# The 1/8 of attention's scores moved from q to the split of k, and work moved between DVE, ACT and POOL

**Profile.** The page is one execution under the profiler, slowest core; times in us unless marked ns, Lnnn a source line. Parts: engine busy times, 40 slices in busy tenths (PEclk is TensorE's granted clock), DMA queues, the critical chain, the costliest instruction groups (busy, mean ns, idle before and its releaser), DMA issues. The chain is left out here.

```text
span 831.5 us, 15711 instructions
## 1 busy us (share of the span) xinstructions
PE 734.3 (88%) x4201; PEld 607.0 (73%) x4202; DVE 479.3 (58%) x1154; ACT 384.1 (46%) x822; POOL 262.5 (32%) x240
## 2 busy tenths in 40 slices
PE   3798998989997899999999997199999989999981
PEld 2677777777776688888888875078888878888871
DVE  3888878888773667575766663635431155244213
ACT  2577777878772223223232441145433265445225
POOL 1667767677654222222213151000100001011002
PEclk9899999999999999999999998599999999999996
DMA  6453544435400030000000021557161048162500
GB/s 155 122 136 96 131 115 121 135 99 128 113 17 15 1 115 15 24 25 13 25 13 25 13 80 74 182 200 267 65 218 50 37 179 296 38 242 82 204 21 9
DMA packets 33956, 80.97 MB, mean 97 GB/s; under 512 B 4785, under 2 KB 8881, under 8 KB 33905
## 3 DMA queue, kind: packets, MB, share of 16 engines
q1 hardware_dynamic: 29808, 69.58, 27.3%
q0 software_dynamic: 3520, 9.74, 3.1%
q10 hardware_dynamic: 576, 1.06, 0.3%
HBM read 68.51 MB, written 13.69 MB: 99 GB/s over the span
## 5 line engine op out<-in xcount | busy, mean ns | idle before, releaser
L1336 POOL DMA_INDIRECT out<-moe_y,moe_token x25 | 28.4, 1138 | 276.7 <-ACT moe_y L1365 276.2
L299 ACT CAST att_pt_hi<-att_t_ps 128x512 fp32r<-128x512 f32 (+2 forms) x128 | 58.3, 482 | 56.8 <-PE att_t_ps L521 49.3
L1422 DVE TENSOR_TENSOR moe_ht_lo<-moe_ht_ps,moe_ht_hi 128x1024 fp32r<-128x1024 f32 x25 | 30.6, 1222 | 88.7 <-ACT moe_ht_hi L1359 88.7
L381 DVE TENSOR_REDUCE att_neg_max<-att_s_ps 128x1 f32<-128x512 f32 (+3 forms) x112 | 58.4, 545 | 35.0 <-PE att_s_ps L497 21.2
L1502 PE MATMUL moe_h_ps<-w_hi,moe_x_hi 128*128 x168 | 69.0, 410 | 4.3 <-DVE moe_x_lo L1418 2.2
L1533 PE MATMUL moe_y_ps<-w_hi,moe_ht_hi 128*128 x168 | 68.8, 409 | 2.2 <-DVE moe_ht_lo L1422 2.2
L388 DVE TENSOR_TENSOR att_pt_lo<-att_t_ps,att_pt_hi 128x512 fp32r<-128x512 f32 (+2 forms) x128 | 66.8, 541 | 1.8 <-ACT att_pt_hi L299 1.4
L530 PE MATMUL att_o_hi<-att_pt_hi,att_v_hi 128*64 128x320 f32 (+2 forms) x160 | 48.5, 303 | 21.6 <-DVE att_pt_lo L388 21.6
L1502 PE MATMUL moe_h_ps<-w_lo,moe_x_hi 128*128 x168 | 67.1, 399 | 0.0
L1533 PE MATMUL moe_y_ps<-w_lo,moe_ht_hi 128*128 x168 | 67.0, 399 | 0.0
L1502 PE MATMUL moe_h_ps<-w_hi,moe_x_lo 128*128 x168 | 66.9, 398 | 0.0
(11 more groups left out here) (237 smaller groups left out, 1981.6 us busy)
## 6 DMA issues: line engine op xcount, KB each, us to landing
w_raw<-in_w SPq DMA_DIRECT2D x64, 512.0 KB, 5.7
att_k_raw<-in_kT SPq DMA_DIRECT2D x32, 288.0 KB, 4.0
att_q_raw<-in_qT SPq DMA_DIRECT2D x32, 288.0 KB, 4.1
moe_x_row<-routed SPq DMA_DIRECT2D x25, 258.0 KB, 2.9
att_v_raw<-in_v SPq DMA_DIRECT2D x32, 160.0 KB, 3.0
att_w_raw<-in_w_in SPq DMA_DIRECT2D x8, 256.0 KB, 3.6
att_w_raw<-in_w_out SPq DMA_DIRECT2D x8, 256.0 KB, 3.1
routed<-ffn_padding SPq DMA_DIRECT2D x4, 258.0 KB, 3.6
```

The source lines that it names most:

```text
L299: done = nc.scalar.copy(dst(pt_hi), src)
L381: done = v.tensor_reduce(neg_max[:, b, c:c + 1], score[u][:, c0:c0 + min(P * (i + 1), SEQ)], AX_X, ALU.max, negate=True)
L1422: v.tensor_tensor(ht_lo[:, :], ht_ps[:, :], ht_hi[:, :].bitcast(F32), ALU.subtract).then_inc(ht_lo_ready, 1)
```

**Old kernel.**

| | before |
|---|---|
| median of 3 runs | 832.93 us (830.0 to 833.29) |
| profiled execution, its own time | 833.32 us |
| its span in the profile | 831.5 us |
| PE busy, share of the span | 734.3 us, 88% |
| DVE busy | 479.3 us, 58% |
| ACT busy | 384.1 us, 46% |
| POOL busy | 262.5 us, 32% |
| PE busy in 100 to 140 us (attention) | 36.50 of 40 us |
| DVE busy in 100 to 140 us | 32.66 of 40 us |
| ACT busy in 100 to 140 us | 30.66 of 40 us |
| POOL busy in 100 to 140 us | 27.16 of 40 us |

**Task.**

```python
# attention: B, H, S, D = 4, 8, 576, 64
scores = (1.0 / np.sqrt(D)) * np.matmul(q, k.transpose(0, 1, 3, 2))
scores = np.where(mask, scores, -1e9)         # blocks of 64, causal
attn = np.exp(scores - scores.max(-1, keepdims=True))
attn = attn / (attn.sum(-1, keepdims=True) + 1e-9)
x = np.matmul(attn, v)                        # -> 2304 tokens x 512
# dense layer, d_ff 1024
h = x @ w_in
solu = h * softmax(h)
x = (layer_norm(solu) * g_ln) @ w_out
# experts: 8, d_ff 1024, each token goes to the argmax of x @ w_gate
for e in range(8):
    ye = np.maximum(x[mask] @ w1[e], 0.0) @ w2[e]
    out[mask] = gate_w[mask, None] * eom[mask, e, None] * ye
```

**Modification.** Attention's factor 1/8 was applied to q by an operation of DVE of its own (`scale_q`). Now ACT multiplies by it when it makes the high part of k, and DVE multiplies by it in the operation that makes the low part of k, which POOL did before. DVE's low part of M1 now stands ahead of q's cast, and that of L0 ahead of `invert`. The cast of the weights' high part goes from DVE to POOL. ACT's high part of k goes from the end of the pass to its first third and is made one pass later, and POOL makes q's low part first in its pass. The order of q's and k's loads is swapped in the queue. In the experts' stage PE reads the row numbers of the last seven slots together, ahead of the last slots, and reads an expert's number and parity inside the branch only.

```diff
             def pair(p, b, chunk):
                 if has(p + 2):
-                    sp.wait_ge(k_split, p + 2)
-                    load_heads(k_raw, kT, p + 2, k_in)
+                    sp.wait_ge(q_split, p + 2)
+                    load_heads(q_raw, qT, p + 2, q_in)
...
-            def low_k(i, b):
-                pool.wait_ge(k_high, i + 1)
-                g.tensor_tensor(k_lo[:, b], k_raw[:, :].rearrange("p (h s) -> p h s", h=2),
-                                k_hi[:, b].bitcast(F32), ALU.subtract).then_inc(k_split, 1)
...
-            def low_weights(i, b, lo, c):
+            def split_weights(i, b, hi, lo, c, loaded):
+                wait_alone(pool, *loaded, walked)
+                g.tensor_copy(hi[:, bass.ds(c, 1), :], w_raw[:, b:b + 1, :]).then_inc(w_hi, 1)
                 pool.wait_ge(w_hi, i + 1)
...
-            def pair(p, b, lo, c):
+            def pair(p, b, *weights):
                 if has(p + 1):
-                    low_k(p + 1, 1 - b)
-                split_v(0, p)
-                if has(p + 1):
-                    pool.wait_ge(v_split[0], p + 1)
+                    if not is_first(p):
+                        pool.wait_ge(v_split[1], p)
                     low_q(p + 1, 1 - b)
                     pool.wait_ge(q_split, p + 2)
+                split_v(0, p)
                 if not is_first(p):
                     widen(p - 1, 1 - b)
-                low_weights(p, b, lo, c)
+                split_weights(p, b, *weights)
                 split_v(1, p)
...
             def high_k(i, b):
                 act.wait_ge(k_in, 32 * (i + 1))
-                nc.scalar.copy(k_hi[:, b], k_raw[:, :].rearrange("p (h s) -> p h s", h=2)).then_inc(k_high, 1)
+                nc.scalar.mul(k_hi[:, b], k_raw[:, :].rearrange("p (h s) -> p h s", h=2), HD ** -0.5).then_inc(k_high, 1)
...
                 if back:
                     copy_lo(0, p - 1)
+                if has(p + 1):
+                    high_k(p + 1, 1 - b)
                 high("M0", p, b)
...
                 exps("L0", p + 1, 1 - b)
-                if has(p + 2):
-                    high_k(p + 2, b)
...
-            def scale_q(i):
+            def high_q(i, b):
                 dve.wait_ge(q_in, 32 * (i + 1))
-                v.tensor_scalar(q_raw[:, :], q_raw[:, :], HD ** -0.5, None, ALU.mult).then_inc(q_scaled, 1)
-
-            def high_q(i, b):
-                dve.wait_ge(q_scaled, i + 1)
                 v.tensor_copy(q_st[:, b], q_raw[:, :].rearrange("p (h s) -> p h s", h=2)).then_inc(q_high, 1)
 
-            def high_weights(hi, c, b, sem_in, value):
-                dve.wait_ge(sem_in, value)
-                v.tensor_copy(hi[:, bass.ds(c, 1), :], w_raw[:, b:b + 1, :]).then_inc(w_hi, 1)
+            def low_k(i, b):
+                dve.wait_ge(k_high, i + 1)
+                v.scalar_tensor_tensor(out=k_lo[:, b], in0=k_raw[:, :].rearrange("p (h s) -> p h s", h=2), scalar=HD ** -0.5,
+                                       in1=k_hi[:, b].bitcast(F32), op0=ALU.mult, op1=ALU.subtract).then_inc(k_split, 1)
...
-            def pair(p, b, weights):
+            def pair(p, b):
                 back = not is_first(p)
                 row_max("D", p, b)
-                if has(p + 1):
-                    scale_q(p + 1)
                 if back:
                     low("M1", p - 1, 1 - b)
-                row_max("C", p, b)
                 if has(p + 1):
                     high_q(p + 1, 1 - b)
+                row_max("C", p, b)
+                low("L0", p, b)
                 if back:
                     invert(p - 1, 1 - b)
-                low("L0", p, b)
                 row_max("L1", p, b)
                 low("M0", p, b)
-                high_weights(*weights)
+                if has(p + 1):
+                    low_k(p + 1, 1 - b)
                 row_max("M1", p, b)
...
             def up(s, b):
-                row, e, par = row_of(s), read(pe, 0, s, E - 1), read(pe, 1, s, 1)
+                row = row_of(s)
 
                 def products():
+                    e, par = read(pe, 0, s, E - 1, row is None), read(pe, 1, s, 1, row is None)
                     if type(s) is int and s > TILES:
                         pe.wait_ge(relu_ready, s)
...
                 for k in range(UNROLL):
                     slot(UNROLL * i + k, k)
+            for s in range(TILES, SLOTS):
+                row_of(s)
             for s in range(UNROLL * whole, SLOTS):
                 slot(s, s % UNROLL, left=SLOTS - s)
```

More of the change, by code:

```diff
@@ L98, in attention @@
         consts = sem("consts")
-        q_scaled, q_high, k_high = sem("q_scaled"), sem("q_high"), sem("k_high")
+        q_high, k_high = sem("q_high"), sem("k_high")
         v_high = sem("v_high")
@@ L174, in pair @@
                 if has(p + 2):
-                    sp.wait_ge(q_split, p + 2)
-                    load_heads(q_raw, qT, p + 2, q_in)
+                    sp.wait_ge(k_split, p + 2)
+                    load_heads(k_raw, kT, p + 2, k_in)
                     sp.wait_ge(w_lo, p + 1)
@@ L241, in split_v @@
                 g.tensor_tensor(v_lo[:, h], raw, v_hi[:, h].bitcast(F32), ALU.subtract).then_inc(v_split[h], 1)
-            def low_weights(i, b, lo, c):
+            def split_weights(i, b, hi, lo, c, loaded):
+                wait_alone(pool, *loaded, walked)
+                g.tensor_copy(hi[:, bass.ds(c, 1), :], w_raw[:, b:b + 1, :]).then_inc(w_hi, 1)
                 pool.wait_ge(w_hi, i + 1)
-                g.tensor_tensor(lo[:, bass.ds(c, 1), :], w_raw[:, b:b + 1, :], win_or_out(lo)[:, bass.ds(c, 1), :].bitcast(F32),
+                g.tensor_tensor(lo[:, bass.ds(c, 1), :], w_raw[:, b:b + 1, :], hi[:, bass.ds(c, 1), :].bitcast(F32),
                                 ALU.subtract).then_inc(w_lo, 1)
-            def win_or_out(lo):
-                return win_hi if lo is win_lo else wout_hi
             def widen(p, b):
@@ L255, in widen @@
                 g.tensor_copy(inv_wide[:, :, :], row_inv[:, b, 0:8].unsqueeze(2).broadcast_to([P, 8, HD])).then_inc(widened, 1)
-            def pair(p, b, lo, c):
+            def pair(p, b, *weights):
                 if has(p + 1):
-                    low_k(p + 1, 1 - b)
-                split_v(0, p)
-                if has(p + 1):
-                    pool.wait_ge(v_split[0], p + 1)
+                    if not is_first(p):
+                        pool.wait_ge(v_split[1], p)
                     low_q(p + 1, 1 - b)
                     pool.wait_ge(q_split, p + 2)
+                split_v(0, p)
                 if not is_first(p):
                     widen(p - 1, 1 - b)
-                low_weights(p, b, lo, c)
+                split_weights(p, b, *weights)
                 split_v(1, p)
-            pair(0, 0, win_lo, 0)
-            pair(1, 1, win_lo, 1)
+            pair(0, 0, win_hi, win_lo, 0, (w_dma, 16))
+            pair(1, 1, win_hi, win_lo, 1, (w_dma, 32))
             with pool.Fori(1, FC // 2) as t:
                 for b in (0, 1):
-                    pair(2 * t + b, b, win_lo, 2 * t + b)
+                    pair(2 * t + b, b, win_hi, win_lo, 2 * t + b, (w_dma, 16 * (2 * t + b + 1)))
             with pool.Fori(FC // 2, FC - 1) as t:
                 for b in (0, 1):
-                    pair(2 * t + b, b, wout_lo, 2 * t + b - FC)
-            pair(LAST - 1, 0, wout_lo, FC - 2)
-            pair(LAST, 1, wout_lo, FC - 1)
+                    c = 2 * t + b - FC
+                    pair(2 * t + b, b, wout_hi, wout_lo, c, (g_scaled, c + 1))
+            pair(LAST - 1, 0, wout_hi, wout_lo, FC - 2, (g_scaled, FC - 1))
+            pair(LAST, 1, wout_hi, wout_lo, FC - 1, (g_scaled, FC))
             widen(LAST, 1)
@@ L343, in pair @@
                 exps("L0", p + 1, 1 - b)
-                if has(p + 2):
-                    high_k(p + 2, b)
             high_k(0, 0)
             exps("L0", 0, 0)
-            high_k(1, 1)
             act.wait_ge(g_in, 16)
@@ L446, in pair @@
                 low("L1", p, b)
-            scale_q(0)
             high_q(0, 0)
@@ L452, in _ @@
                             q_st[HD:P, 0].bitcast(F32), ALU.subtract).then_inc(q_split, 1)
-            dve.wait_ge(k_high, 1)
-            v.tensor_tensor(k_lo[:, 0], k_raw[:, :].rearrange("p (h s) -> p h s", h=2),
-                            k_hi[:, 0].bitcast(F32), ALU.subtract).then_inc(k_split, 1)
+            low_k(0, 0)
             row_max("L0", 0, 0)
             row_max("M0", 0, 0)
-            pair(0, 0, (win_hi, 0, 0, w_dma, 16))
-            pair(1, 1, (win_hi, 1, 1, w_dma, 32))
-            with dve.Fori(1, FC // 2) as t:
+            pair(0, 0)
+            pair(1, 1)
+            with dve.Fori(1, FC - 1) as t:
                 for b in (0, 1):
[L462 to L467, removed]
+                    pair(2 * t + b, b)
+            pair(LAST - 1, 0)
+            pair(LAST, 1)
             low("M1", LAST, 1)
@@ L1274, in experts, with read @@
         loaded = {}
-        def read(eng, what, slot, most):
```

(3 more changed lines are left out.)

**Predicted.** Attention was taken to be bound by PE's chain, its idle time nearly all one wait per pair. The sum was 832.9 - 16 (pairs) - 1 (start) - 1 (end) = 815 us, range 809 to 823 us.

**Effect.** Run time went down by 0.56%.

The changed kernel takes 828.27 us (median of 7 runs, 826.29 to 829.77), the kernel before in the same rounds 832.93 us (830.0 to 836.0): a ratio of 0.9944, with an interval of 0.9922 to 0.9967. That is 4.7 us, where 18 were forecast. The profiled execution of the changed kernel took 828.27 us, its span is 826.4 us.

The account below looks back on a forecast made before the run.

Parts of the forecast that it names:

- PE's wait for M1's low part: Attention, products with v of the second head: PE idles 1.5 us a pair; most of it goes once q's scaling goes.
- DVE's new low part of k: Attention, DVE's list: the operation gained is of the scaling's size, estimated at 1.5 us.
- PE waits for nothing behind it: Attention: the low part of k stands where PE is not yet waiting for anything behind it.
- 0.3 to 0.5 us a pair come back: Attention: new short waits, on ACT's high part of k ahead of M0's or on POOL's widening, return this much.
- the estimate of 1.1 us a pair: Attention: net saving a pair after the new short waits, over 15 pairs 16 us.
- POOL's widening of the inverse: Attention: one named place for the new short waits of 0.3 to 0.5 us a pair; if late, part of the 840 us case.
- the first scaling saves 1 us at the start: Start of the kernel: the first scaling of q, about 1 us, goes.
- the experts' stage saves 1 us: Unused slots at the end: half of 2.22 us ahead of PE's transposes, taken for PE's reads, is saved.
- The strongest way to the other side: Attention: DVE's low part of k or POOL's widening comes late, PE waits 2 us in 15 pairs, about 840 us; slower: 0.03.

**Why the prediction was right or wrong.**

**The main cause.** The gain in attention was made and given back in the same pair. The change takes 1.51 us of DVE's work (the scaling of q) from ahead of the low part that PE waited for, and that wait of 1.45 us a pair went: its line shows 16.0 us before and 0.3 us after, in 160 us of attention. But it also put the low part of L0 ahead of DVE's inversion of the row sums, and so the addition on 128x9 values fell into POOL's low part of q, which takes 2.65 us. DVE's addition was then held until POOL's operation ended, 1.66 us instead of 0.16, and everything behind it on DVE, above all the low part of k and that of D, came 1.5 us late. PE waited 0.67 us for the one and 0.76 us for the other. A pair took 14.82 us before and 14.88 us after. With DVE's inversion (the addition and the reciprocal) moved ahead of q's cast and nothing else changed, a pair took 13.84 us and the kernel 813.88 us, 19 us less than the kernel before; with the addition left out at its place, 13.83 us and 812.13 us. Conversely the same swap of the inversion and L0's low part in the kernel before, without any of the other changes, stretched the addition to 2.31 us and cost 15.8 us. That POOL's low part of q is the holder shows within each of these kernels: the last two of its 16 additions, at which POOL makes none, took 0.16 us. No run moved POOL's operation itself.

The 4.7 us that the kernel did gain lie outside the steady pairs. Attention's part alone took 2.7 us less than the kernel before and the experts' part alone 1.7 us less. How much of that is the change's own is open, since profiles of the same code with different granted clocks lie 2.4 to 2.5 us apart at the start of the experts' stage.

The Trainium skill, SBUF — State Buffer, section "Who interferes with whom", has the mechanism: VectorE (DVE) and GpSimd (POOL) share a pair of ports as an exclusive lock; "Whoever issues first gets the shared pair for the whole instruction; the other **fully blocks** (not throttle)", and copies, casts and `tensor_scalar` of VectorE may run in a mode that takes it. This case's traces agree: the addition, a TENSOR_SCALAR, ended 0.02 to 0.05 us after POOL's operation, both in the changed kernel, where it began some 1.04 us into that operation, and in the kernel before with the swap, where it began 0.38 us into it.

**Step by step.**

- That PE's wait for M1's low part costs 1.5 us a pair, and that the change removes it: right, as said. (A pair took 14.82 us in the kernel before, a little less than the 15 us that it was put at.)
- That DVE's new low part of k costs as much as the scaling did, 1.5 us: the number came out, 1.46 us, and 1.35 to 1.38 us in the kernels without the hold, but by luck. Half of the scaling's 1.51 us was a hold, as the next but one point says, while the new operation takes this long by itself: 1.36 us at the start of the changed kernel, where POOL was idle. That PE waits for nothing behind it was wrong in the changed kernel, where the hold made PE wait 0.67 us for k's low part, and right in the kernels without the hold.
- That 0.3 to 0.5 us a pair come back, so that 1.1 us a pair and 16 us in all remain: this is the step that failed. All of the 1.5 us a pair came back, by an operation that I had not looked at. I had taken DVE's operations at the durations that they had in the old order, and passed over the move of L0's low part ahead of the inversion. The addition's 0.16 us held only where POOL was idle. The kernel before began it at 127.98 us, and POOL its low part of q at 128.21: the old list escaped the hold by 0.23 us.
- The stretched scaling itself had shown the hold. It took 1.51 us while POOL was busy with the low part of k, and 0.76 us at the start of the kernel, where POOL was idle. I took the 1.51 us for the operation's price. In the kernel before:

```profile
8.58 0.76 DVE L393 TENSOR_SCALAR att_q_raw<-att_q_raw 128x1152 f32<-128x1152 f32 x1 [8.46 <-DMA att_q_raw<-in_qT]
...
122.85 2.66 POOL L226 TENSOR_TENSOR att_k_lo<-att_k_raw,att_k_hi 128x1152 fp32r<-128x1152 f32 x1 [3.32 <-ACT att_k_hi L313]
124.62 1.51 DVE L393 TENSOR_SCALAR att_q_raw<-att_q_raw 128x1152 f32<-128x1152 f32 x1
```

- In a kernel without the hold the estimate of 1.1 us a pair was near: with the inversion moved ahead of q's cast a pair went from 14.82 to 13.84 us, 1.0 us less, with a wait of 0.6 us at POOL's widening of the inverse, which I had named as a place for it.
- That the first scaling saves 1 us at the start: it took 0.76 us, and the first row maximum of L0 came 0.6 us sooner (13.75 for 14.37 us). By the row maximum of D of the second pass the changed kernel was 1.8 us ahead (33.30 for 35.08 us). The granted clock differs there between the traces, 0.91 before and 0.96 after from 20 to 60 us, and the kernel with attention's part alone, the same code, had its second at 31.80 us at a clock of 1.00. What share is the change's is open.
- That the experts' stage saves 1 us: 1.7 us measured with this part alone, with the same doubt about the clock. Between the traces before and after, the stretch behind the last product, the unused slots, shrank by 1.8 us (19.1 to 17.3 us) and the last product by 1.5 us at another granted clock, while two pauses of 0.46 and 0.42 us, with half a microsecond of slower work behind them, appeared where PE now reads the row numbers together.
- The strongest way to the other side was that DVE hands over k's low part after PE asks for it, at 2 us a pair. The first half did happen, at 0.67 us in place of 2 us, and with the 0.76 us ahead of the spread of the inverse it cancelled the gain, not more. Its reason, a full DVE list, did not hold: the same list without the hold made PE wait for neither.

The profiles of before and after also differ by about 3 us near 505 us, in the dense layer's last tiles, where the granted clock was 0.78 from 500 to 510 us in the one and 1.00 in the other. Nothing was changed there. Whether such differences of the clock fall on the kernels by chance or follow from the change, no run shows, so the sum of the two parts, 4.4 us, is no proof that the 4.7 us are the change's own work.

**What to carry to other kernels.**

Before DVE work is reordered or POOL work moved, mark on the timeline when POOL's long operations run, and look at which copies, casts and tensor-scalar operations of DVE will fall into them: a tiny one can cost the rest of POOL's operation. Its old duration is no guide. A line whose longest and shortest durations differ by much at one shape is a sign that this kernel has such holds: the scaling took 0.76 to 1.56 us in the kernel before. But the operation that is held next need not show it: the addition took 0.157 to 0.164 us in the kernel before, and up to 1.73 us in the changed one. Place such an operation ahead of what releases POOL, as moving the inversion did here for 14 us. Then look for the next wait, since a DVE operation on two inputs in SBUF held POOL in turn.

**What the runs showed of the hardware.**

- Even an operation on 9 columns is held for all that is left of POOL's operation: it took 1.66 us where it began 1.0 us into it, 2.31 us where it began 0.4 us into it, and 0.16 us where POOL was idle.
- Not every DVE operation is held. The 128x9 reciprocal took 0.20 us under a running POOL operation. DVE's subtractions and row maxima from PSUM weren't held either: on 512 columns they took 0.68 and 0.69 us with POOL's operation running and 0.69 us without it.
- It works in the other direction too. While DVE made the low part of k from two tensors of SBUF, POOL's cast of v took 1.58 us in place of 0.45 (with the addition left out), and its copy of the inverse 1.74 us in the changed kernel (0.61 us in the kernel before). The Trainium skill, SBUF — State Buffer, section "Who interferes with whom", says that a VectorE instruction with two SBUF inputs contends with a GpSimd instruction that reads SBUF; these numbers agree.
- The last product of the experts' stage, 24 matmuls after 2.2 us of idle PE, took 7.41 to 7.43 us in the three profiles with the old experts' stage and 5.88 to 5.89 us in the four with the new one. In the kernel before the granted clock was 0.66 from 805 to 810 us, between the two levels of 1.2 and 2.4 GHz, and in the changed kernel it was 1.00; the idle time ahead was the same. Why the clock fell in the one only, I have not found.
